# Routing steps of the last tile moved into the slots of attention's steps for the next

### What is the reference?

```
# 1. attention over B=4, H=8, S=768, D=48: a decaying state per head
for t in range(S):
    cur = einsum('bhd,bhe->bhde', u * kt, vt)
    y[:, :, t] = einsum('bhd,bhde->bhe', rt, state + cur)
    state = wt[..., None] * state + einsum('bhd,bhe->bhde', kt, vt)
x = y as [3072 tokens, 384]
# 2. feed-forward, 384 -> 2048 -> 384
h = x @ w_in;  g = h * cos(h);  x = g @ w_out
# 3. soft routing: 8 experts x 4 slots
logits = x @ phi                                  # [3072, 32]
d = softmax of logits over the tokens;  slot_input = d.T @ x
slot_out = expert MLP of slot_input               # relu(. @ w1[e]) @ w2[e]
out = (softmax of logits over the slots) @ slot_out
```

### Which lines change?

Routing begins at slot 3, not 2, and its steps get new numbers, so that on TensorE the transposes of x stand in slots 3, 4, 5 (before 2, 3, 4), the logits in 6 (5), the first small transpose in 9 (7), the second in 11 (10) and the sums in 13 (12). On VectorE the maximum moves from slot 6 to 7, the token step from 8 to 10, the copy of the weights from 11 to 12 and the accumulation from 13 to 14; on ScalarE the exponentials move from slot 9 to 10, the slot in which VectorE now makes one of their inputs. No instruction is added or removed.

```diff
--- before.py
+++ after.py
@@ -116,7 +116,12 @@
 
 
 POST_USES = DK + 4
-POST_SLOT = 2
+POST_SLOT = 3
+
+
+PE_POST = {"x2T": [0, 1, 2], "logits": 3, "tokens": 6, "weights": 8, "sums": 10}
+DVE_POST = {"max": 4, "tokens": 7, "weights": 9, "sums": 11}
+ACT_POST = {"exps": 7}
 
 HALF = DM // 2
 PAIRS_OUT = NT * CH // 8
@@ -797,10 +802,10 @@
                     a.activation(x2[:, c, :], yb[c][:, 0:DM], ACT.Copy, scale=-1.0).then_inc(x2_done, 1)
 
             def post(T, step):
-                if 0 <= step < DK:
+                if step in PE_POST["x2T"]:
                     wait(act, pb_full, T, POST_USES, step + 1)
                     a.copy(x2T[:, step, :], pb[:, 0:TT]).then_inc(pb_read, 1)
-                if step == 7:
+                if step == ACT_POST["exps"]:
 
                     wait(act, max_done, T, 1, 1)
                     a.activation(alpha[:, :], run_max[:, :], ACT.Exp, bias=neg_max[:, 0:1]).then_inc(exp_done, 1)
@@ -1094,14 +1099,14 @@
                     last.then_inc(y_step, 1)
 
             def post(T, step):
-                if 0 <= step < DK:
+                if step in PE_POST["x2T"]:
 
                     wait(pe, x2_done, T, CH, CH)
                     wait(pe, pb_read, T, POST_USES, step)
                     for c in range(CH):
                         last = t.transpose(pb[:, c * P:(c + 1) * P], x2[:, c, step * P:(step + 1) * P], ident[:, :])
                     last.then_inc(pb_full, 1)
-                if step == 3:
+                if step == PE_POST["logits"]:
                     if T == 0:
                         pe.wait_ge(phi_in, 16)
                     wait(pe, pb_read, T, POST_USES, DK)
@@ -1111,13 +1116,13 @@
                             last = t.matmul(pb[NS * c:NS * (c + 1), 0:P], phi[:, k, :], x2T[:, k, c * P:(c + 1) * P],
                                             start=(k == 0), stop=(k == DK - 1), skip_group_check=True)
                     last.then_inc(pb_full, 1)
-                if step == 5:
+                if step == PE_POST["tokens"]:
                     wait_apart(pe, (pb_read, T, POST_USES, DK + 1))
                     t.transpose(pb[:, 0:CS], lT[:, :], ident[0:CS, 0:CS]).then_inc(pb_full, 1)
-                if step == 8:
+                if step == PE_POST["weights"]:
                     wait_apart(pe, (exp_done, T, 3, 2), (pb_read, T, POST_USES, DK + 2))
                     t.transpose(pb[:, 0:CS], lT[:, :], ident[0:CS, 0:CS]).then_inc(pb_full, 1)
-                if step == 10:
+                if step == PE_POST["sums"]:
                     wait(pe, pb_read, T, POST_USES, DK + 3)
                     for c in range(CH):
                         last = t.matmul(pb[NS * c:NS * (c + 1), 0:DM], dtok[:, c, :], x2[:, c, :], start=True, stop=True)
@@ -1548,7 +1553,7 @@
             NPOST = 4
 
             def post(T, step, own):
-                if step == 4:
+                if step == DVE_POST["max"]:
                     wait(dve, pb_full, T, POST_USES, DK + 1)
                     v.tensor_copy(lT[:, :], pb[0:CS, 0:P]).then_inc(pb_read, 1)
                     wait(dve, pb_read, T, POST_USES, DK + 1)
@@ -1558,17 +1563,17 @@
                     v.tensor_scalar(new_max[:, :], tile_max[:, :], run_max[:, 0:1], None, ALU.max).then_inc(pchain, nth(own))
                     wait(dve, pchain, T, NPOST, own[0])
                     v.tensor_scalar(neg_max[:, :], new_max[:, :], -1.0, None, ALU.mult).then_inc(max_done, 1)
-                if step == 6:
+                if step == DVE_POST["tokens"]:
                     wait(dve, pb_full, T, POST_USES, DK + 2)
                     lt = pb[:, 0:CH * NS].rearrange("p (c n) -> p c n", n=NS)
                     v.tensor_reduce(cmax[:, :], lt, X, ALU.max).then_inc(pchain, nth(own))
                     wait(dve, pchain, T, NPOST, own[0])
                     v.tensor_tensor(ctok[:, :, :], lt, cmax[:, :].rearrange("p (c a) -> p c a", a=1).broadcast_to([P, CH, NS]),
                                     ALU.subtract).then_inc(pb_read, 1)
-                if step == 9:
+                if step == DVE_POST["weights"]:
                     wait(dve, pb_full, T, POST_USES, DK + 3)
                     v.tensor_copy(dtok[:, :, :], pb[:, 0:CH * NS].rearrange("p (c n) -> p c n", n=NS)).then_inc(pb_read, 1)
-                if step == 11:
+                if step == DVE_POST["sums"]:
                     wait(dve, pb_full, T, POST_USES, DK + 4)
                     v.scalar_tensor_tensor(acc[:, 0:DM], acc[:, 0:DM], alpha[:, 0:1], pb[0:CS, 0:DM], ALU.mult, ALU.add).then_inc(pb_read, 1)
                     wait(dve, post_done, T, 1, 0)
```

### What does the profiler show before the change?

The page is one execution under the profiler, slowest core; times in us unless marked ns, Lnnn a source line. Parts: engine busy times, 40 slices in busy tenths (PEclk is TensorE's granted clock), DMA queues, the critical chain, the costliest instruction groups (busy, mean ns, idle before and its releaser), DMA issues.

```text
span 649.9 us, 12212 instructions
## 1 busy us (share of the span) xinstructions
PE 590.4 (91%) x4607; PEld 529.8 (82%) x4607; DVE 414.3 (64%) x834; ACT 365.5 (56%) x804; POOL 244.0 (38%) x196
## 2 busy tenths in 40 slices
PE   2735998999999999999999999999999999987984
PEld 2635998999898989898989989998989899975263
DVE  8858878685867576857686777667675343443123
ACT  1435665575756575667565665657574767753022
POOL 3714754435344434444344343444435133231000
PEclk9998999999999999999999999999999999998798
DMA  9938233240404132221314141414100039975238
GB/s 321 286 103 301 60 112 107 78 147 19 145 23 141 31 96 76 81 92 42 130 38 134 37 135 38 135 38 135 38 20 2 20 125 397 400 252 186 84 124 280
DMA packets 47459, 81.35 MB, mean 125 GB/s; under 512 B 4256, under 2 KB 29984, under 8 KB 47392
## 3 DMA queue, kind: packets, MB, share of 16 engines
q1 hardware_dynamic: 47392, 80.48, 37.4%
HBM read 71.02 MB, written 4.72 MB: 117 GB/s over the span
## 4 chain that ended last, share of the span: by engine, by line
PE 52%; DVE 24%; ACT 14%; issue 5%; DMA 2%; SPq 1%; DVEq 0%; POOL 0%; ACTq 0%; POOLq 0%
PE hb L1077 20%; PE yb L1092 16%; DVE A L1363 5%; DVE zs L1313 4%; ACT ang L788 3%; DVE ang L1537 3%; PE ab L941 3%; ACT ang L790 3%; PE ab L935 2%; DVE ang L1545 2%; DVE A L1352 2%; PE ab L953 2%; ACT ang L777 2%; DVE diag L1359 2%; DMA over_att<-w_dram 2%
## 5 line engine op out<-in xcount | busy, mean ns | idle before, releaser
L664 POOL TENSOR_TENSOR g_lo<-ang,g_hi 128x384 fp32r<-128x384 f32 x128 | 150.1, 1173 | 299.6 <-ACT g_hi L782 299.6
L1077 PE MATMUL hb<-x_hi,win 128*128 128x384 f32 x768 | 228.1, 351 | 10.2 <-DVE x_lo L1530 6.5
L1092 PE MATMUL yb<-wout,g_hi 128*128 128x384 f32 x768 | 196.6, 337 | 0.0
L1077 PEld LDWEIGHTS hb<-x_hi,win 128*128 128x128 f32 x768 | 143.2, 191 | 22.2 <-DVE ang L1545 7.0
L1092 PEld LDWEIGHTS yb<-wout,g_hi 128*128 128x128 f32 x768 | 139.3, 189 | 0.2
L1537 DVE SCALAR_TENSOR_TENSOR ang<-ang,hb 128x384 f32<-128x384 int32 x128 | 70.5, 551 | 101.6 <-ACT ang L777 99.9
L1077 PE MATMUL hb<-x_lo,win 128*128 128x384 f32 x384 | 130.3, 339 | 0.0
L777 ACT ACTIVATE ang<-hb 128x384 int32<-128x384 f32 x128 | 62.6, 489 | 120.1 <-PE hb L1077 120.1
L1092 PE MATMUL yb<-wout,g_lo 128*128 128x384 f32 x384 | 129.0, 336 | 0.0
L1545 DVE SCALAR_TENSOR_TENSOR ang<-ang,hb 128x384 f32<-128x384 f32 x128 | 70.1, 547 | 69.7 <-ACT ang L790 69.7
L788 ACT ACTIVATE ang<-ang 128x384 f32<-128x384 f32 x128 | 67.2, 525 | 57.3 <-DVE ang L1537 57.2
(11 more groups left out here) (237 smaller groups left out, 670.5 us busy)
## 6 DMA issues: line engine op xcount, KB each, us to landing
over_att<-w_dram SPq DMA_DIRECT2D x8, 1536.0 KB, 12.7
zs<-zs_dram SPq DMA_DIRECT2D x16, 384.0 KB, 3.5
zp<-zp_dram SPq DMA_DIRECT2D x16, 384.0 KB, 4.5
kT<-k_by_channel_dram SPq DMA_DIRECT2D x16, 384.0 KB, 5.0
rT<-r_by_channel_dram SPq DMA_DIRECT2D x16, 384.0 KB, 6.6
over_win<-w_dram SPq DMA_DIRECT2D x4, 1536.0 KB, 12.7
over_wout<-w_dram SPq DMA_DIRECT2D x4, 1536.0 KB, 7.4
v_tok<-v_by_token_dram SPq DMA_DIRECT2D x16, 288.0 KB, 3.5
```

Source lines behind the costliest of these rows:

```text
L664: g.tensor_tensor(g_lo[(T * NF + f) % RING][:, :], ang[f % 2][:, :], g_hi[(T * NF + f) % RING][:, :].bitcast(F32), ALU.subtract).then_inc( ...
L1077: last = t.matmul(hb[f % 2][:, 0:TT], win[:, f, w, k, :], x[:, k, :], start=(n == 0), stop=(n == 3 * DK - 1))
L1092: last = t.matmul(yb[c][:, 0:DM], gx[(T * NF + f) % RING][:, c * P:(c + 1) * P], wout[:, f, w, :], start=(f == 0 and n == 0), stop=(f == N ...
```

### How long did it take before?

| what | value |
|---|---|
| time, median of 3 (lowest to highest) | 651.77 us (651.28 to 652.49) |
| span of the profiled execution | 649.9 us |
| TensorE matmuls busy | 590.4 us, 91% |
| VectorE busy | 414.3 us, 64% |
| ScalarE busy | 365.5 us, 56% |
| chain that ended last | PE 52%, DVE 24%, ACT 14%, issue 5% |
| first layer L1077 (`x_hi`), idle before it | 10.2 us of the whole span |
| granted clock from 130 to 540 us | 1.00 in each of six stretches |

### What happened to the run time?

The edit hardly moved the run time (+0.4%).

The changed kernel takes 655.08 us (median of nine executions, 652.83 to 657.12) against 652.01 us before. The ratio is 1.004, with a 95% interval of 1.0025 to 1.0056: slower, by some 2.6 us (0.4% of 652; the medians lie 3.1 us apart). The profiled execution of the changed kernel is the longest of its nine.

The account below looks back on a forecast made before the run. TensorE was taken to bound the kernel where the change acts. Per tile, about 0.4 us gained minus 0.3 lost gave 0.1, over six tiles some 0.5 us: 651.3 us forecast against 652.01 before, range 648.3 to 654.3.

Parts of the forecast that it names:

- TensorE idles only for a few tenths at the groups: On TensorE, weight loads run back to back, with idle time of only a few tenths at groups of routing and attention.
- the gain can only be such idle time: On TensorE, no work is removed, so only idle time at the groups can be gained.
- leaving slot 2 frees nothing: TensorE's slot 2: no gain, because the next first layer waits for VectorE's gate of slot 1 until 269.42 anyway.
- transposes of x and logits change places at their old cost: On TensorE, these groups cost about the same in their new slots.
- the sums' drain stays: On TensorE, the 0.62 us of idle time behind the sums is not recovered by the move.
- about 0.4 us a tile of entry and exit comes back: On TensorE, routing's small groups merged with attention's groups give back about 0.4 us of idle time a tile.
- the gate of slot 9 ends about 0.6 us later: On VectorE, the moved maximum delays this gate about 0.6 us; slot 11's first layer waits, about 0.3 us lost.
- ScalarE's two table loads of 1.28 us: On ScalarE, they move a slot nearer the weighted sums; long slots 11 and 13 should hide most of that.
- The way to slower that the prediction allowed for: Late maximum and table loads delay gates of slots 9, 11 and weights' copy 0.4 us more a tile: about 654 us.

### Why was the prediction wrong?

The prediction was 651.3 us (648.3 to 654.3): 0.4 us a tile gained on TensorE, 0.3 us lost to VectorE, over six tiles. The kernel took 655.08 us.

The main cause: the routing's running maximum, 1.1 us on VectorE, moved from slot 6, where VectorE idled, to slot 7 behind attention's triangle (a copy under a mask), where it has no gap. All that follows came a microsecond later, and the gate of slot 9, VectorE's last step there, which the first layer of slot 11 needs, later still; TensorE waits 1.38 us for it, and slot 10 grew from 3.48 to 4.51 us in a tile. With the maximum alone moved into VectorE's wait ahead of the gate of slot 7, everything else as changed, the kernel took 647.12 us and not 655.08, and slots 2 to 13 of a tile 49.67 us and not 50.98. Of these 1.31 us the maximum by its own length cost 0.56; the other 0.75 went when it was put a slot later still, behind VectorE's copy of attention's diagonal (50.23 us): ahead of that copy, it makes the copy run into an instruction of GpSimd.

- That TensorE idles only for a few tenths at the groups, and that the gain can only be such idle time: right before the change. After it, the largest single idle time in the tile is a wait for VectorE.
- That leaving slot 2 frees nothing, because the next first layer waits for the gate of slot 1 anyway: right; slot 2 took 2.68 us before and 2.67 after.
- That transposes of x and logits change places at their old cost, and that the sums' drain stays: right. Slots 5 and 6 together went from 9.21 to 9.36 us, slots 12 and 13 from 7.90 to 7.94, and the 0.62 us behind the sums stayed. Sharing a slot saved these groups nothing.
- That about 0.4 us a tile of entry and exit comes back: too little, and only in part for that reason. With the maximum moved out of the way 0.69 us came back (50.36 to 49.67 for slots 2 to 13). Most of it looks like waits for ScalarE. Slot 10 lost 0.36 us: the second small transpose, alone there, was loaded 0.11 us after ScalarE's exponential of its input had ended, behind 0.37 us of idle time. Slot 11 lost 0.41 (6.25 to 5.84 us): attention's sums used to wait 0.64 us ahead of their first weight load, because ScalarE made one of their inputs only after its table loads and exponentials, and these now come after it. Shared slots saved 0.15 us, at the first small transpose (slots 7 and 9 together, 8.22 to 8.07). No run moves the exponentials alone, so this division rests on the rows. With only the token step, exponentials, weights and sums moved, and the transposes of x, logits and maximum in their old slots, slots 2 to 13 take 0.87 us less a tile (50.36 to 49.49), and the kernel 645.74 us.
- That the gate of slot 9 ends about 0.6 us later, which costs about 0.3 us a tile: this is the step that failed. Measured from the start of the first layer of slot 7, that gate ended 14.32 us on before the change (302.48 - 288.16) and 15.66 after (309.17 - 293.51), 1.34 us later, and the cost was 1.31 us a tile. The 0.6 is what the list of VectorE's work alone gives: with the maximum put behind the diagonal copy the gate ended 14.87 us on (304.77 - 289.90), 0.55 later, and that cost 0.56 us and not 0.3. What the sum left out is 0.78 us by which the copy itself grew, from 1.89 to 2.67 us, since `g_lo`, GpSimd's subtraction behind each gate, began 0.07 us before it and not 0.47 us after it. The late maximum brought that about too: ScalarE makes `g_hi`, which `g_lo` needs, and it used to take up the next result of the first layer (`hb`) between the gate and `g_hi`, and with the gate late it had done so already, so `g_hi` and then `g_lo` followed the gate more closely (`g_lo` by 1.18 us and not 1.72) than VectorE's copy did (1.25 in both).
- That ScalarE's two table loads of 1.28 us, a slot later, are mostly hidden by long slots: right; no wait of TensorE followed from them in the tile that was read. They came no nearer to the weighted sums, as the prediction had it: these moved by a slot as well.
- The way to slower that the prediction allowed for, late maximum and late table loads together holding the gates of slots 9 and 11 back by a further 0.4 us a tile (about 654 us), is half right: the gate of slot 9 came 0.74 us later than the 0.6 of the sum, by the maximum and the stretched copy; the table loads had no part in it, as the kernel with only the later steps moved shows.

So a tile gained 0.69 us and lost 1.31, where the prediction had 0.4 and 0.3; the first five tiles together grew by 2.8 us. The sixth tile, in which attention has no scans in slot 9, gained 0.41 us (64.77 to 64.37 from slot 2 to slot 2), and from slot 2 of the seventh to the end 0.9 us are gained, so the traces say 1.5 us in all. The timed runs say 2.6 (1.6 to 3.7). What the other microsecond is stays open; against the trace of before, those of the three experiments too come out 0.8 to 1.1 us better than the ratios of their timed runs (5.8 us gained from the first slot 2 to the end with the maximum ahead of the gate, where 4.7 us were timed), so it may lie in that one execution of before.

On the collision, the Trainium skill's page "SBUF — State Buffer", section "SBUF: two separate sides", says that VectorE, in an instruction with two SBUF inputs, and GpSimd, in one that reads SBUF, share one pair of ports as an exclusive lock: the instruction that starts first keeps it for its whole length, and the other one is blocked and not slowed. Both instructions here read two SBUF tiles. The traces agree, nearly to the full length: the copy took 1.89 us and `g_lo` 2.25 when the copy was first, `g_lo` 1.00 and the copy 2.67 when `g_lo` was; from the first start to the last end it was 2.7 us in both orders, where 1.89 and 1.00 one behind the other are 2.89.

### What carries over to other kernels?

When a step moves to another slot, look at what it does to the other engines' lists, not only to the engine whose groups are being tidied: a microsecond that stood in a gap becomes a delay of everything behind it when it is put where the engine has none, and the wait shows two or three slots later, on another engine. Ask of a shift of a few tenths which pairs of instructions change their order of start; here an instruction on GpSimd that had come second in each of these tiles came first, and that cost 0.75 us a tile, more than the 0.56 of the moved step itself. A change of several steps can hold a gain and a loss: the slot table of one tile tells them apart, and half of this change alone is worth 0.8%.

### What did the runs show of the hardware?

VectorE's predicated copy (128 x 1536, from `ident` and `diag`) and GpSimd's subtraction of two SBUF tiles hardly overlap: in either order it takes 2.7 us from the start of the first to the end of the second, where their lengths when first, 1.89 and 1.00 us, add up to 2.89. In VectorE's slot 8 of the six tiles with routing and attention, the copy took 1.89 us in the kernel before and in all three experiments, where it started first, and 2.67 or 2.68 us in the changed kernel, where `g_lo` was ahead (by 0.07 us in the tile shown); `g_lo` took 1.00 us when first and 2.25 to 2.39 us when second. A group of small matmuls among TensorE's long ones costs its own length and a drain of up to 0.62 us; for the transposes of x, the logits and the sums this was the same whether the group had a slot to itself or shared one (9.21 and 9.36 us, 7.90 and 7.94 us for the two slots together). A lone small transpose cost 0.16 us in a slot of its own (3.24 against 3.08 us) and 0.01 behind attention's group (4.99 against 4.98).
